# Attention and two MLPs in one kernel: the seams between stages rewritten

### What is the reference?

```python
# q, k, v: (4, 8, 576, 64); block-causal attention, blocks of 64
scores = scale * np.matmul(q, k.transpose(0, 1, 3, 2))
scores = np.where(block_i >= block_j, scores, -1000000000.0)
attn = np.exp(scores - np.max(scores, axis=-1, keepdims=True))
attn = attn / (np.sum(attn, axis=-1, keepdims=True) + 1e-09)
x = np.matmul(attn, v)            # to (2304 tokens, 512)
# MLP1: w_gate, w_val (512, 1536), w_out (1536, 512)
g = x @ w_gate
x = (g * (1.0 / (1.0 + np.exp(-g))) * (x @ w_val)) @ w_out
# MLP2: w_in (512, 2048), w_out (2048, 512)
h = x @ w_in
out = np.where(h > 0.0, h, np.exp(np.minimum(h, 0.0)) - 1.0) @ w_out
```

### What does the change do?

It reorders attention's periods on every engine, the loads and the order tables with them. The first pair's q is loaded from ScalarE's queue, its k first on SyncE's; scores wait for the tails of k and q only where they use them; the warm-up has 15 transposes instead of 18, and 7 more stand before the first tails. At the last pair, gate steps come earlier, one more weight unit is split by GpSimd before the loop of splits, and VectorE folds the last pair's output after its first MLP1 step. TensorE's MLP1 chunks are written out. MLP2's first four steps split g in their own step, x_lo is made in four parts, and the last chunk's tiles are signalled, copied and stored one by one.

```diff
-    WARM_UP = 18
+    WARM_UP = 15
+    STAY_WARM = 7
+    PROMPT = 4
...
-        KQ_ORDER = (('q', 1), ('t', 1), ('k', 1))
-        S_ORDER = ((2, 0), (1, 0), (0, 0), (4, 0), (3, 0), (6, 0), (5, 0))
+        KQ_ORDER = (('q', 1), ('k', 1), ('t', 1))
+        S_ORDER = ((0, 0), (1, 0), (2, 0), (4, 0), (3, 0), (6, 0), (5, 0))
...
@@ sync: period
-                move(n - 2, 1)
-                move(n - 2, 0)
-                load_q(n + 2)
-                if n < NU0 + NRAW:
-                    load_unit(n)
-                spread_rcp(n - 2)
-                load_v(n + 1)
-                load_tails(n + 2)
-                load_k(n + 2)
-                if n == PAIRS:
-                    load_unit(NU0 + NRAW)
-                store_rcp(n - 1)
+                load_k(n + 1)
+                if n + 1 < NU0 + NRAW:
+                    load_unit(n + 1)
+                move(n - 2, 0)
+                if n == PAIRS + 1:
+                    load_unit(NU0 + NRAW + 3)
+                load_tails(n + 1)
+                spread_rcp(n - 2)
+                load_v(n + 1)
+                if n == PAIRS:
+                    load_unit(NU0 + NRAW)
+                store_rcp(n - 1)
+                if n == PAIRS:
+                    load_unit(NU0 + NRAW + 1)
+                load_q(n + 2)
+                move(n - 1, 1)
+                if n == PAIRS:
+                    load_unit(NU0 + NRAW + 2)
...
@@ gpsimd: denominators
-                    at_least(gp, s_done, NG_S * PAIRS)
+                    at_least(gp, s_done, NG_S * (PAIRS - 1))
+                    at_least(gp, kq_done, 3 * PAIRS)
                     split_lo(NU0)
+                    split_lo(NU0 + 1)
@@ tensor: scores
-                at_least(pe, w_out, max(w_at[what, n] for what in ("k", "t", "q")))
+
+                at_least(pe, w_out, max(w_at[what, n] for what in (("k", "t", "q") if i == NG_S - 1 else ("k", "q"))))
@@ tensor: period
                 transpose_probs(n - 1, 3)
                 transpose_probs(n - 1, 4)
-                outputs_early(n - 1, 0)
+                scores(n, 0)
                 transpose_probs(n - 1, 2)
-                scores(n, 2)
-                scores(n, 1)
-                transpose_probs(n - 1, 6)
-                scores(n, 0)
-                transpose_probs(n - 1, 5)
-                outputs_early(n - 1, 1)
                 if n == PAIRS:
                     at_least(pe, w_split, NU0)
                     at_least(pe, x_split, 1)
+                    at_least(pe, p_done, p_at[NB - 1, n - 1])
+                    gate(0, 0, 0)
+                scores(n, 1)
+                scores(n, 2)
+                transpose_probs(n - 1, 6)
+                outputs_early(n - 1, 1)
+                transpose_probs(n - 1, 5)
+                scores(n, 4)
+                outputs_early(n - 1, 0)
+                if n == PAIRS:
                     at_least(pe, p_done, NB * PAIRS)
-                    gate(0, 0, 0)
-                scores(n, 4)
+                    gate(0, 0, 1)
+                scores(n, 3)
                 transpose_q(n + 1)
-                scores(n, 3)
+                transpose_k(n + 1)
+                transpose_probs(n, 1)
+                scores(n, 6)
+                outputs_late(n - 1, 1)
+                scores(n, 5)
+                if n == -1:
+                    stay_warm(STAY_WARM)
                 transpose_tails(n + 1)
-                transpose_probs(n, 1)
-                outputs_late(n - 1, 1)
-                scores(n, 6)
-                scores(n, 5)
                 transpose_probs(n, 0)
-                transpose_k(n + 1)
                 outputs_late(n - 1, 0)
-                if n == PAIRS:
-                    gate(0, 0, 1)
@@ tensor: out1_step, MLP1, out2_step
-                        pe.wait_ge(x_done, PAIRS)
+                        at_least(pe, o_out, 3 * PAIRS)
...
-            mlp_chunks(pe, mlp1_chunk)
+            for c in range(NCH):
+                mlp1_chunk(c, c % 2, first=c == 0)
...
+                    if last_step:
+                        last.then_inc(y2_last, 1)
+                if not last_step:
+                    last.then_inc(y2_acc, 1)
@@ scalar: first loads, MLP1's first chunk, MLP2
+            for h in range(2):
+                act.dma_start(q_nat[:, :, h, :], full_tiles(q_rows, 0)[:, :, h, :]).then_inc(q_in, 16)
...
                     if first and f == 0:
-                        act.wait_ge(x_done, PAIRS)
-                        act.wait_ge(w_split, NU0 + KD)
-                        hi_units(mlp1_units, NU0, KD, KD + 2)
+                        hi_units(mlp1_units, NU0, KD + 1, KD + 2)
                     elif first:
+                        if f == 1:
+                            act.wait_ge(x_done, PAIRS)
...
+            at_least(act, s_done, NG_S * PAIRS)
+            hi_units(mlp1_units, NU0, KD, KD + 1)
...
-                    if f > 0:
+                    if first and f < PROMPT:
+                        g_to_hi(c, f)
+                        if f == 0:
+                            y1_to_x(NCH - 1)
+                    elif f == 0:
+                        g_to_hi(c - 1, NF2 - 1)
+                    elif not (first and f == PROMPT):
                         g_to_hi(c, f - 1)
@@ vector: MLP1, MLP2 (g_to_lo as g_to_hi above)
+                    if first and f == 0:
+                        last_pair_to_x()
...
-                    if f == 4 and not last:
-                        x_to_lo(NCH + c + 1, c + 1, 1 - par)
+                    if KD <= f < 2 * KD and not last:
+                        x_to_lo_part(c + 1, 1 - par, f - KD)
...
-            y2_to_sb(NCH - 1)
+            dve.wait_ge(y_free, 16 * NCH)
+            for t in range(1, TT, 2):
+                dve.wait_ge(y2_last, t + 1)
+                dve.tensor_copy(y_sb[:, t, :], ps_y[:, t * BANK:(t + 1) * BANK]).then_inc(y2_sb[t], 1)
```

More of the change, by code:

```diff
@@ L114, in build_program @@
         kq_tail = sb("kq_tail", [P, 2, D], FP32, attn)
+        v_nat = sb("v_nat", [P, 2, QT, D], FP32, attn)
         k_hi, k_lo, q_hi, q_lo = [], [], [], []
@@ L118, in build_program @@
             k_lo.append(sb(f"k_lo{c}", [P, S], FP32R, attn))
-        for c in range(2):
             q_hi.append(sb(f"q_hi{c}", [P, NB, P], FP32R, attn))
             q_lo.append(sb(f"q_lo{c}", [P, NB, P], FP32R, attn))
-        v_nat = sb("v_nat", [P, 2, QT, D], FP32, attn)
         probs = [sb(f"probs{b}", [P, (b // 2 + 1) * P], FP32, attn) for b in range(NB)]
@@ L161, in build_program @@
         ps_h = [ps(f"ps_h{g}", BANK) for g in range(NG)]
+        ps_h = [ps_h[g] for g in (2, 1, 0, 3)]
         ps_y = ps("ps_y", 4 * BANK)
-        S_AT = (0 * BANK, 0 * BANK + SPLIT_Q, 1 * BANK, 1 * BANK + SPLIT_Q, 2 * BANK, 0 * BANK, 2 * BANK, 0 * BANK, 2 * BANK - S // 2)
+        S_AT = (1 * BANK, 1 * BANK + SPLIT_Q, 2 * BANK, 2 * BANK + SPLIT_Q, 0 * BANK, 0 * BANK, 1 * BANK, 0 * BANK, 2 * BANK - S // 2)
         GROUPS = ((0, 1), (2, 3), (4,), (5,), (6,), (7,), (8,))
@@ L178, in build_program @@
         EARLY = 25
-        KQ_ORDER = (('q', 1), ('t', 1), ('k', 1))
-        S_ORDER = ((2, 0), (1, 0), (0, 0), (4, 0), (3, 0), (6, 0), (5, 0))
+        KQ_ORDER = (('q', 1), ('k', 1), ('t', 1))
+        S_ORDER = ((0, 0), (1, 0), (2, 0), (4, 0), (3, 0), (6, 0), (5, 0))
         PT_ORDER = ((3, -1), (4, -1), (2, -1), (6, -1), (5, -1), (1, 0), (0, 0))
[L185 to L195, removed]
+        PV_ORDER = (('Be', -1), ('Ae', -1), ('Bl', -1), ('Al', -1))
+        P_ORDER = ((7, -1), (0, 0), (1, 0), (4, 0), (3, 0), (2, 0), (6, 0), (5, 0), (8, 0))
+        KQ_HI_ORDER = (('q', 1), ('k', 1), ('t', 1))
+        PT_HI_ORDER = ((2, -1), (6, -1), (5, -1), (1, 0), (0, 0), (3, 0), (4, 0))
+        O_ORDER = (('early', -1), ('B', -1), ('A', -1))
+        MAX_ORDER = ((6, 0), (5, 0), (8, 0), (7, 0), (1, 1), (0, 1), (3, 1), (4, 1), (2, 1))
+        W_ORDER = ((6, -1), (5, -1), ('q', 1), (1, 0), ('k', 1), ('t', 1), (0, 0), (3, 0), (4, 0), (2, 0))
+        W_FILLED = ((3, -1, 1), (4, -1, 2), (2, -1, 0), (6, -1, 1), (5, -1, 0), ('q', 1, 2), ('k', 1, 1),
+                    (1, 0, 0), ('t', 1, 2), (0, 0, 0))
+        S_FILLED = ((0, 0, 1), (1, 0, 2), (2, 0, 0), (4, 0, 1), (3, 0, 0), (6, 0, 1), (5, 0, 0))
+        O_FILLED = (('early', -1, 1), ('B', -1, 0), ('A', -1, 1))
         PERIODS = range(-6, PAIRS + 6)
@@ L262, in p_view @@
             return src.rearrange("p (j q) -> p j q", q=P)
-        O_EARLY, O_LATE = 0 * BANK, (1 * BANK, 1 * BANK)
+        O_EARLY, O_LATE = 1 * BANK, (1 * BANK, 0 * BANK)
         def in_units(w, slots, b):
@@ L304, in build_program @@
         consts = sem("consts")
+        ones_set = sem("ones_set")
         pads_zeroed = sem("pads_zeroed")
@@ L312, in build_program @@
         kq_hi_done = sem("kq_hi_done")
+        qa_hi_done = sem("qa_hi_done")
         s_done = sem("s_done")
@@ L351, in build_program, with row, full_tiles @@
         y2_acc = sem("y2_acc")
+        y2_last = sem("y2_last")
         y2_sb = [sem(f"y2_sb{t}") for t in range(TT)]
```

(144 more changed lines are left out.)

### What did one profiled run look like?

One profiled execution on the slowest core, in us unless ns is written; L12 is line 12 of the kernel. 1 busy time (PEld: TensorE's weight loads), 2 busy tenths in 40 slices (PEclk: granted clock), 3 DMA queues, 4 the chain that ended last, 5 costly groups with the idle time before them and its releaser, 6 DMA issues.

```text
span 1071.4 us, 15836 instructions
## 1 busy us (share of the span) xinstructions
PE 1052.6 (98%) x6098; PEld 1000.7 (93%) x6098; DVE 461.7 (43%) x918; ACT 407.5 (38%) x969; POOL 214.3 (20%) x219
## 2 busy tenths in 40 slices
PE   7999999899999999999999999999999999999998
PEld 6999999899999999999999999889999999999997
DVE  6988989542232232232322322533333333333332
ACT  5999999743221221211211234532222222222221
POOL 3477776854000000000000023720000000000000
PEclk8999999999999999999999999999999999999999
DMA  4566556243000000000000022410000000000000
GB/s 99 131 150 149 141 141 162 68 140 97 1 1 1 1 1 1 2 1 1 1 1 1 1 60 63 136 28 30 1 1 30 1 29 0 0 29 0 31 1 30
DMA packets 76163, 47.15 MB, mean 44 GB/s; under 512 B 60992, under 2 KB 60992, under 8 KB 76096
## 3 DMA queue, kind: packets, MB, share of 16 engines
q1 hardware_dynamic: 76096, 46.23, 16.3%
HBM read 36.70 MB, written 4.79 MB: 39 GB/s over the span
## 4 chain that ended last, share of the span: by engine, by line
PE 89%; POOL 4%; DMA 2%; ACT 2%; DVE 1%; SPq 1%; issue 1%; ACTq 0%; POOLq 0%; DVEq 0%
PE ps_h L710 27%; PE ps_y L786 18%; PE ps_h L802 18%; PE ps_y L733 13%; PE ps_o L652 4%; PE ps_w L641 3%; PE ps_s L628 2%; PE ps_s L630 2%; PE ps_s L629 2%; DMA rcp_cols<-rcp_rows 1%; PE ps_w L587 1%; POOL o_sum L545 1%; POOL Wg L503 1%; POOL v_both L521 0%; POOL Wo L503 0%
## 5 line engine op out<-in xcount | busy, mean ns | idle before, releaser
L786 PE MATMUL ps_y<-Wo,Wg 128*128 128x512 f32 x648 | 161.5, 394 | 1.8 <-DVE Wg L1160 1.8
L1143 DVE TENSOR_TENSOR act_t<-ps_h,act_t 128x384 f32<-128x384 f32 x72 | 40.1, 557 | 261.6 <-ACT act_t L952 261.6
L997 ACT ACTIVATE act_t<-ps_h 128x384 f32<-128x384 f32 x96 | 47.2, 491 | 273.6 <-PE ps_h L802 270.8
L710 PE MATMUL ps_h<-x_hi,Wg 128*128 128x384 f32 x576 | 146.7, 335 | 1.5 <-POOL Wv L503 0.8
L802 PE MATMUL ps_h<-x_hi,Wv 128*128 128x384 f32 x576 | 147.3, 336 | 0.0
L733 PE MATMUL ps_y<-u_hi,Wo 128*128 128x384 f32 x576 | 146.3, 334 | 0.7 <-issue 0.7
L710 PE MATMUL ps_h<-x_hi,Wv 128*128 128x384 f32 x576 | 146.2, 334 | 0.0
L786 PEld LDWEIGHTS ps_y<-Wo,Wg 128*128 128x128 f32 x648 | 120.3, 188 | 24.9 <-DVE Wg L1160 2.8
L1175 DVE TENSOR_SCALAR act_t<-act_t 128x384 f32<-128x384 f32 x96 | 38.4, 400 | 243.9 <-ACT act_t L997 243.9
L952 ACT ACTIVATE act_t<-ps_h 128x384 f32<-128x384 f32 x72 | 35.4, 492 | 248.5 <-PE ps_h L710 248.5
L802 PEld LDWEIGHTS ps_h<-x_hi,Wv 128*128 128x128 f32 x576 | 105.9, 188 | 6.1
(11 more groups left out here) (92 smaller groups left out, 1845.0 us busy)
## 6 DMA issues: line engine op xcount, KB each, us to landing
raw<-in_moe_w_out SPq DMA_DIRECT2D x28, 256.0 KB, 2.7
o_sum<-o_both SPq DMA_DIRECT2D x32, 144.0 KB, 2.3
rcp_cols<-rcp_rows SPq DMA_DIRECT2D x32, 144.0 KB, 3.4
q_nat<-in_q SPq DMA_DIRECT2D x32, 128.0 KB, 2.4
k_nat<-in_k SPq DMA_DIRECT2D x32, 128.0 KB, 2.5
v_nat<-in_v SPq DMA_DIRECT2D x32, 128.0 KB, 3.2
raw<-in_moe_w_in SPq DMA_DIRECT2D x16, 256.0 KB, 2.9
out<-y_sb SPq DMA_DIRECT2D x5, 768.0 KB, 3.6
```

The costliest lines, as they stand in the source:

```text
L710: last = pe.matmul(dst[:, 0:CH], in_cols(slots, part, kt, f), x, start=(kt == 0 and i == 0), stop=(kt == KD - 1 and i == 2))
L786: last = pe.matmul(ps_y[:, t * BANK:(t + 1) * BANK], g[f % NG][:, toks], w[part], start=(f == 0 and i == 0), stop=(f == NF2 - 1 and i == 2))
L997: act.activation(act_t[f % 2][:, :], ps_h[f % NG][:, 0:CH], ACT.Exp).then_inc(e_done, 1)
L1143: dve.tensor_tensor(a, g[:, 0:CH], a, ALU.mult).then_inc(gs_done, 1)
```

### What were the times without the change?

| | us |
|---|---|
| median of three runs | 1074.74 |
| the profiled execution, its own time | 1073.15 |
| its span in the trace | 1071.4 |
| TensorE (PE) busy | 1052.6 |
| VectorE (DVE) busy | 461.7 |
| ScalarE (ACT) busy | 407.5 |
| GpSimd (POOL) busy | 214.3 |

### What was expected?

The prediction took TensorE to bound the kernel, with only idle and slow-clock time at the seams to win: 3 + 1.5 + 1.2 + 0.6 + 1.2 + 0.5 = 8 us, less 1, leaves 7: 1067.7 us, range 1063.0 to 1073.0.

### Faster or slower?

Faster: a run takes 1.2% less time than it did.

The changed kernel takes 1061.64 us, the median of four runs (1061.55 to 1062.51), against 1074.72 us for the kernel before in as many runs (1074.44 to 1076.07): the ratio is 0.9878, with a 95% interval of 0.9861 to 0.9895, or 13.1 us less. The traced runs took 1061.67 and 1073.15 us, so the two traces differ by 11.5 us only (spans of 1059.9 and 1071.4 us).

A forecast was written before the change was run, and what follows sets the result against it.

The forecast's parts named there:

- 1 us off for attention's new order: Attention: VectorE and ScalarE busy 45.05 and 47.65 of 50 us, so a new order can add waits; 1 us lost.
- Start: Before the first scores: they come about 1.5 us earlier and most of the slow clock goes; together about 3 us.
- Last pair and first w_out step: Attention to MLP1: gate step before last transposes, about 1.5 us; earlier first w_out step, 0.7 us, perhaps 0.5 us from splits.
- The jump back in MLP1's loop: MLP1 on TensorE: the loop's jump, which cost 0.6 us, is gone.
- MLP2's first steps: MLP2's start: splitting g in its own step removes about 1.2 us of 1.8 us of waits for g_lo.
- End: After the last matmul: ScalarE has one tile left to copy instead of two in 1.09 us; 0.5 us won.
- The rival of slower periods: Attention's 16 pairs: new order adds some 0.7 us per period, 11 us lost, about 1078 us; chance of slower 0.05.

The follow-up runs named there:

- first trace: The kernel before, unchanged, in its first profiled run: 1073.15 us, with a span of 1071.4 us.
- second trace of the kernel before: The kernel before, unchanged, profiled again: 1075.05 us, with a span of 1073.2 us; it stands for the usual run.
- MLP parts alone: The kernel before with only MLP1's written-out chunks, g split in its own step, x_lo in four parts and last tiles one by one: 1068.52 us, ratio 0.9948.

### Why was the prediction wrong?

The forecast was 1067.7 us with 1063.0 us as the low end; the kernel takes 1061.64. The direction and the reason (TensorE idle and at half clock at the seams, matmul work unchanged) were right. The gain was sized at 7 us and is 13.1 us: one term had the wrong sign, and all others but the start were too small.

The main cause of the faster kernel is that TensorE no longer stands still at the seams, above all around the last pair of attention. It won about 4.6 us from the last pair's scores to the first step of MLP1's output product (w_out), as the traces' start times show (199.36 to 222.04 us before, 194.43 to 212.50 us after); a wait of 2.19 us in front of the last pair's probabilities is gone there. With the MLP parts and the end put back the kernel lost 4 to 4.6 us, and with the start put back 3.1 us. What remains of the 13.1 us had no run of its own: 5.4 to 6.0 us by subtraction. The traces put 1.6 + 4.6 - 0.7 = 5.5 us on attention's periods and the last pair's seam, some 0.3 us of which belongs to the start.

The step that failed is the one that took 1 us off for attention's new order, because VectorE and ScalarE were nearly full there. The new order did not cost 1 us but won 1.2 to 1.6 us over 14 periods. A busy share says how little slack an engine has, and not whether its order makes it wait: from 20 to 190 us ScalarE waited 5.0 us for GpSimd's fold, seven times, in the old order and never in the new one. TensorE's waits behind it, 1.5 us in all with 1.0 of them in these periods, are a row of the first trace's waits, and the sum had no term for them. Each cost more from start to start than its idle time.

The other terms, with what they measured:

- Start, forecast 3 us: 3.1 us with the start put back. The size was right. Of it, the slow clock was put at about 2 us; without the filler transposes the median rose by 1.0 us, which is not clear of the noise, and the clock was low for 6.8 us in the traced run, which took 2.4 us more.
- Last pair and first w_out step, forecast 1.5 + 1.2 us: 4.6 us, less 0.7 us given back at the next wait, for MLP1's value weights. The mechanism was right. Only part of the 2.4 us wait was booked as won; all of it went, and one of 0.4 us came up earlier, ahead of the last pair's scores. The waits of 0.5 and 0.3 us between it and the first w_out step were not counted.
- The jump back in MLP1's loop, forecast 0.6 us: 0.9 to 1.1 us in the two traces of the kernel before. The profile's "idle before" counts only until the next instruction starts; the start-to-start time of that step is 7.1 to 7.3 us instead of 6.24.
- MLP2's first steps, forecast 1.2 us: 2.2 us. In the second trace of the kernel before these waits were three and 2.5 us, and each costs more start to start than its idle time.
- End, forecast 0.5 us: 1.2 us. Only the shorter chain of copies was counted. The stores are issued one behind another in 1.3 us, and the first now goes out while the last matmuls run.

The rival of slower periods (0.7 us in each) did not come: they are 0.05 us longer and more even.

The start's gain did not come by itself. With 20 filler transposes alone in the kernel before, the start was 2.1 us faster and the kernel was not (1074.93 against 1075.02 us): the value weights' splits ended only 0.4 us earlier, TensorE waited 2.1 us for them instead of 0.9, and the clock fell to half speed behind that wait. In the changed kernel the wait is 1.3 us and the clock stays at 1.00, though TensorE comes there 9.2 us earlier, since the weights' loads and splits were moved up as well (the splits end at 226.78 us, 8.9 us before those of the second trace of the kernel before).

Open: four runs with the MLP parts alone gained 6.5 us, some 2 us more than these parts are worth. In the trace the surplus stands ahead of anything changed: the same 18 warm-up transposes took 3.49 us instead of 4.10, the first scores came 1.0 us earlier, and the slow-clock stretch lasted 3.4 us instead of 6.8. Why the clock ran otherwise there wasn't settled. Nor was any run made with attention's order or the last pair's seam alone.

### What carries over to other kernels?

Sum the seams by start-to-start times between marks with equal work, and take every row of waits of the bounding engine, the small ones too; idle rows alone came to about two thirds of what was won here (14.1 us in the second trace of the kernel before against 5.1 us, of a difference of 13.3 us). Before crediting time won at a seam, look at the next wait that another stream sets (here the weight splits): won alone, the start's 2 us were swallowed there. Where the next pair's work used to hide a wait, the last pair has nothing to hide it with, and independent work from the following stage belongs in that place.

### What did the runs show of the hardware?

TensorE's clock fell from 2.4 to 1.2 GHz (granted 1.00 to 0.50) not only behind the 3.3 to 3.6 us wait at the start, where it stayed low for 6 to 7 us, but once also in mid-kernel, behind a wait of 2.1 us, for about 3 us in which TensorE was working all the time. At the start of the changed kernel without fillers it fell behind waits of 1.8 and 0.4 us. A wait of 1.3 us at MLP1's value weights left it at 1.00. The low stretch at the start is not the same in each run of one start: from 9.4 to 16.2 us in the first trace of the kernel before, from about 11 to 14.5 us in the run with the MLP parts alone. The mean granted clock of the kernel before went from 0.994 to 0.997 over its runs, and the run with the longest span, 1074.3 us, was among those at 0.994. The Trainium skill, "TensorE: Matmul & The Clock Gate", section "What's actually happening", says that the number of slow matmuls differs from run to run of the same kernel, with the phase of the clock gate when the kernel starts. These traces agree that it varies, with the two stretches just named; none of them shows the phase.

The jump back in MLP1's loop on TensorE cost 0.8 to 1.1 us start to start in the four traces that have it, of which the profile shows 0.5 to 0.8 us as idle. It is not a price of every jump: MLP2's loop jumps back once as well, and in both traces of the kernel before its steps from 700 us on all follow each other in 4.18 or 4.19 us.
